# Second expert matmul by row blocks on the four quarters of TensorE, and the first two tiles' work reordered

## The edit

The w2 stage gives each quarter of the array two of the eight blocks of 128 rows of w2 and all 512 output columns, instead of all blocks and 128 columns: eight matmuls of 512 columns for each expert instead of 32 of 128 columns. Each half of a weight piece has a semaphore of its own, and TensorE waits for the halves one after the other, in the w1 stage too. The four partial sums are added by the turn that follows: a matmul with four stacked 32x32 identities in place of the transpose, four of them for 512 columns, after two copies of 256 columns in place of one of 128. The stacked identity is made on VectorE ahead of the stage. One `occupy(2)` becomes `occupy(3)`.

At the start, the k loads of the first two tiles are issued from ScalarE's queue instead of SyncE's; ScalarE does the exponentials of the first half-tile before it copies the second tile's q; and VectorE, not ScalarE, copies the second tile's k.

```diff
--- before.py
+++ after.py
@@ -101,11 +101,12 @@
     slot_m = place("slot_masked", [P, E * (KC * SLOTS + SPE)], tail + 17536)
     pick = place("pick", [P, QUADS, 6, SLOTS], tail + 17536, f32r)
     comb4 = place("combine4", [P, 2, TILES, 2, 2, SLOTS], tail + 21760)
-    so = place("slot_out", [P, P], tail + 26880)
+    so = place("slot_out", [P, D], tail + 21760)
     hid = place("hid", [P, CHUNK], tail + 27392)
     so_t = place("slot_out_t", [P, KC, SLOTS], tail + 27392)
     rmax = place("rmax", [P, 3, NT], tail + 28416)
     rtot = place("rtot", [P, 1], tail + 28672)
+    stack = place("stacked_ident", [P, SLOTS], tail + 26880)
 
 
     wp = place("wp", [P, DFF], early, f32r)
@@ -134,7 +135,7 @@
         q_ld, k_ld = [sem("q_in0"), sem("q_in1")], [sem("k_in0"), sem("k_in1")]
         vv_in = [sem(f"v_in{i}") for i in range(VRING)]
         phi_zeroed, phi_in = sem("phi_zeroed"), sem("phi_in")
-        ring_in = [sem(f"ring_in{i}") for i in range(RING)]
+        ring_in = [[sem(f"ring_in{i}_{half}") for half in range(2)] for i in range(RING)]
         win_in = [sem(f"w_in_in{n}") for n in range(2 * KC)]
         wout_in = [sem(f"w_out_in{n}") for n in range(PARTS)]
         pool_step = sem("pool_step")
@@ -232,6 +233,9 @@
                 b, t = divmod(n, TILES)
                 wait(sp, k_turned, n - 1)
                 for src, dst, landed in ((q, q_in, q_ld), (k, k_in, k_ld)):
+
+                    if n < 2 and dst is k_in:
+                        continue
                     sp.dma_start(dst[0:ROWS[t], n % 2, :, :], src[b, :, t * P:t * P + ROWS[t], :].rearrange(
                         "h p d -> p h d")).then_inc(landed[n % 2], 16)
 
@@ -245,7 +249,7 @@
                 src, dst = piece(n)
                 half = src.shape[1] // 2
                 sp.dma_start(dst[:, i * half:(i + 1) * half, :], src[:, i * half:(i + 1) * half, :])\
-                  .then_inc(ring_in[n % RING], 16)
+                  .then_inc(ring_in[n % RING][i], 16)
 
             def load_piece(n):
                 if n == EARLY_RING:
@@ -406,20 +410,25 @@
                 act.activation(gmax[:, 3:4], gmax[:, 3:4], ACT.Exp)
                 act.activation(soft[:, :, :], soft[:, :, :], ACT.Exp).then_inc(softened, 1)
 
+            for n in range(2):
+                act.dma_start(k_in[:, n, :, :], k[0, :, n * P:(n + 1) * P, :].rearrange("h p d -> p h d"))\
+                   .then_inc(k_ld[n], 16)
             turn_q(0)
             turn_k(0)
             for m in range(LAST):
                 if m % 2 == 0 and 0 <= m // 2 - 2 < NT:
                     copy_out(m // 2 - 2)
-                if m % 2 == 1 and turns_in(m - 1) is not None:
+                if m % 2 == 1 and m > 1 and turns_in(m - 1) is not None:
                     turn_k(turns_in(m - 1))
                 if batch_at(m, SOFT_AT) is not None:
                     soften(batch_at(m, SOFT_AT))
                 if 1 <= m <= UNITS:
                     copy_probs(m - 1)
+                if m == 0:
+                    exps(0)
                 if turns_in(m) is not None:
                     turn_q(turns_in(m))
-                if m < UNITS:
+                if 0 < m < UNITS:
                     exps(m)
 
             act.wait_ge(row_shifted, 1)
@@ -586,6 +595,11 @@
                 if m < UNITS:
                     merge(m)
                     mask(m)
+                if m == 1:
+
+                    dve.wait_ge(k_turned, 2)
+                    dve.tensor_copy(k_t[:, 1, :, :], k_bank(1)[:, :].rearrange("p (a m) -> p a m", m=P))\
+                       .then_inc(k_copied, 1)
                 if m == 4:
                     dve.wait_ge(consts, BATCHES + 4)
                 if output_in(m) is not None:
@@ -653,6 +667,7 @@
                 dve.tensor_copy(comb_t[:, b * SEQ + P * (TILES - 1):(b + 1) * SEQ],
                                 bank[7 - 3 * (b % 2)][:, 0:ROWS[-1]]).then_inc(comb_copied, 1)
 
+            dve.tensor_reduce(stack[:, :], ident[:, :].rearrange("p (j s) -> p s j", s=SLOTS), AX.X, ALU.add)
             split_combine(0)
             split_combine(1)
             dve.wait_ge(ring_used, E)
@@ -669,7 +684,8 @@
                 if b + 2 < BATCHES:
                     split_combine(b + 2)
             dve.wait_ge(ring_used, 2 * E)
-            dve.tensor_copy(so[:, :], bank[2][:, 0:P]).then_inc(so_copied, 1)
+            for i in range(2):
+                dve.tensor_copy(so[:, i * CHUNK:(i + 1) * CHUNK], bank[2][:, i * CHUNK:(i + 1) * CHUNK])                   .then_inc(so_copied, 1)
             dve.wait_ge(so_turned, 1)
             dve.tensor_copy(so_t[:, :, :], bank[3][:, 0:P].rearrange("p (j s) -> p j s", s=SLOTS))\
                .then_inc(so_ready, 1)
@@ -922,8 +938,9 @@
             pe.wait_ge(slot_ready, 1)
             for n in range(E):
                 _, w = piece(n)
-                pe.wait_ge(ring_in[n % RING], 32 * (n // RING + 1))
                 for c in range(KC):
+                    if c % 2 == 0:
+                        pe.wait_ge(ring_in[n % RING][c // 2], 16 * (n // RING + 1))
                     for j in range(QUADS):
                         ins = pe.matmul(bank[0][SLOTS * j:SLOTS * (j + 1), 0:CHUNK], slot_view[:, n, c, :],
                                         w[:, c, j * CHUNK:(j + 1) * CHUNK], start=(n == 0 and c == 0),
@@ -937,20 +954,26 @@
 
             occupy(3, bank[2])
             pe.wait_ge(hid_ready, 1)
+
+
             for n in range(E):
                 _, w = piece(E + n)
-                pe.wait_ge(ring_in[(E + n) % RING], 32 * ((E + n) // RING + 1))
-                for c in range(FC):
+                for i in range(2):
+                    pe.wait_ge(ring_in[(E + n) % RING][i], 16 * ((E + n) // RING + 1))
                     for j in range(QUADS):
-                        ins = pe.matmul(bank[2][SLOTS * j:SLOTS * (j + 1), 0:P], hid_view[:, n, c, :],
-                                        w[:, c, j * P:(j + 1) * P], start=(n == 0 and c == 0),
-                                        stop=(n == E - 1 and c == FC - 1), tile_position=(0, SLOTS * j))
+                        c = QUADS * i + j
+                        ins = pe.matmul(bank[2][SLOTS * j:SLOTS * (j + 1), :], hid_view[:, n, c, :], w[:, c, :],
+                                        start=(n == 0 and i == 0), stop=(n == E - 1 and i == 1),
+                                        tile_position=(0, SLOTS * j))
                 ins.then_inc(ring_used, 1)
                 if n < BATCHES:
                     turn_combine(n)
-            occupy(2, bank[0])
-            pe.wait_ge(so_copied, 1)
-            pe.transpose(bank[3][:, 0:P], so[:, :], ident[:, :]).then_inc(so_turned, 1)
+            occupy(3, bank[0])
+            for c in range(KC):
+                pe.wait_ge(so_copied, c // 2 + 1)
+                ins = pe.matmul(bank[3][:, c * SLOTS:(c + 1) * SLOTS], so[:, c * P:(c + 1) * P], stack[:, :],
+                                start=True, stop=True)
+            ins.then_inc(so_turned, 1)
             occupy(2, bank[0])
             pe.wait_ge(so_ready, 1)
             pe.wait_ge(comb_copied, BATCHES)
```

## The computation

```python
# q, k, v: (4, 8, 576, 64); x: (2304, 512); phi: (512, 32); w1: (8, 512, 1024); w2: (8, 1024, 512)
scores = scale * q @ k.T + bias (masked); attn = softmax(scores); x = attn @ v
...
slot_input = d.T @ x                                # 8 experts x 4 slots = 32 rows
for e in range(8):
    h = np.maximum(slot_input[e] @ w1[e], 0.0)      # 4 x 1024
    slot_out[e] = h @ w2[e]                         # 4 x 512
x = softmax(logits) @ slot_out
...
h = x @ w_in                                        # w_in: (512, 2048)
g = h * np.clip(h + 3.0, 0.0, 6.0) / 6.0
return g @ w_out                                    # w_out: (2048, 512)
```

## Where the time went without the edit

| | |
|---|---|
| three runs | 440.99, 442.54, 442.86 us (median 442.54) |
| profiled execution: its time | 440.78 us |
| its span | 438.9 us |
| TensorE busy | 422.9 us (96%) |
| TensorE's share of the chain that ended last | 87% |
| w2 matmul records (L945) | 512, mean 293 ns, from 184.3 to 208.1 us |
| granted TensorE clock 199 to 201, 203 to 205, 205 to 207, 207 to 209 us | 1.00, 0.82, 0.50, 0.82 |
| DMA traffic 170 to 175, 200 to 210, 220 to 230 us | 209, 395, 35 GB/s |
| last w2 matmul ends, first w_in matmul (L963) starts | 208.4, 209.54 us |
| first w_out matmul (L1004) starts | 217.24 us |
| second w_in half (L963, into "routes") starts | 220.18 us |

### Profiler output for the unedited kernel

The page is one execution under the profiler, slowest core; times in us unless marked ns, Lnnn a source line. Parts: engine busy times, 40 slices in busy tenths (PEclk is TensorE's granted clock), DMA queues, the critical chain, the costliest instruction groups (busy, mean ns, idle before and its releaser), DMA issues.

```text
span 438.9 us, 10447 instructions
## 1 busy us (share of the span) xinstructions
PE 422.9 (96%) x3882; PEld 351.2 (80%) x3882; DVE 230.9 (53%) x697; ACT 212.5 (48%) x601; POOL 69.9 (16%) x112
## 2 busy tenths in 40 slices
PE   7799999999999999997998999999999999999996
PEld 6688888878888876677777888888888888888885
DVE  4458685877678666140454444354444445344442
ACT  3878777777777711000645434433434434443431
POOL 1233133223223302000667000000000000000000
PEclk9999999999999999998999999999999999999999
DMA  9948978797797393999910101010000101010101
GB/s 182 272 128 250 267 220 239 234 262 214 206 285 207 105 348 127 387 386 397 397 50 2 48 1 48 0 48 0 24 24 0 48 0 48 0 48 0 48 1 49
DMA packets 75495, 61.42 MB, mean 140 GB/s; under 512 B 57792, under 2 KB 57792, under 8 KB 75456
## 3 DMA queue, kind: packets, MB, share of 16 engines
q1 hardware_dynamic: 75456, 60.89, 45.7%
HBM read 56.16 MB, written 4.72 MB: 139 GB/s over the span
## 4 chain that ended last, share of the span: by engine, by line
PE 87%; DVE 5%; ACT 4%; issue 2%; DMA 1%; POOL 0%; SPq 0%; DVEq 0%
PE probs_turned L1004 23%; PE out_turned L1004 22%; PE scores L775 7%; PE probs_turned L784 4%; PE scores L945 4%; PE out_turned L800 4%; PE scores L986 4%; PE routes L831 3%; PE scores L928 3%; PE out_turned L804 3%; ACT probs L400 2%; PE turns L815 2%; PE turns L758 2%; PE scores L741 1%; PE turns L748 1%
## 5 line engine op out<-in xcount | busy, mean ns | idle before, releaser
L693 DVE SCALAR_TENSOR_TENSOR g<-u,scores 128x512 f32<-128x512 f32 x72 | 49.5, 688 | 106.8 <-ACT u L438 106.8
L443 ACT ACTIVATE g_hi<-g 128x512 fp32r<-128x512 f32 x72 | 45.5, 632 | 114.5 <-PE out_turned L1004 113.8
L400 ACT ACTIVATE probs<-probs,rowmin 128x128 f32<-128x128 f32 (+1 forms) x160 | 62.0, 391 | 3.5 <-DVE rowmin L511 3.5
L1004 PE MATMUL probs_turned<-w_out_hi,g_hi 128*128 128x512 f32 x144 | 57.2, 397 | 1.5 <-ACT g_hi L443 1.2
L1004 PE MATMUL probs_turned<-w_out_lo,g_hi 128*128 128x512 f32 x144 | 56.9, 395 | 0.0
L1004 PE MATMUL probs_turned<-w_out_hi,g_lo 128*128 128x512 f32 x144 | 56.0, 389 | 0.0
L1004 PE MATMUL out_turned<-w_out_hi,g_hi 128*128 128x512 f32 x144 | 56.0, 389 | 0.0
L1004 PE MATMUL out_turned<-w_out_hi,g_lo 128*128 128x512 f32 x144 | 56.0, 389 | 0.0
L1004 PE MATMUL out_turned<-w_out_lo,g_hi 128*128 128x512 f32 x144 | 56.0, 389 | 0.0
L699 DVE TENSOR_TENSOR g_lo<-g,g_hi 128x512 fp32r<-128x512 f32 x72 | 50.7, 704 | 2.8 <-ACT g_hi L443 2.8
L438 ACT ACTIVATE u<-scores 128x512 f32<-128x512 f32 x72 | 41.9, 581 | 2.1 <-PE scores L986 2.1
(11 more groups left out here) (137 smaller groups left out, 661.8 us busy)
## 6 DMA issues: line engine op xcount, KB each, us to landing
weight_ring<-in_moe_w_dram SPq DMA_DIRECT2D x32, 1024.0 KB, 7.3
out_dram<-y SPq DMA_DIRECT2D x18, 256.0 KB, 2.0
q_in<-in_q_dram SPq DMA_DIRECT2D x16, 256.0 KB, 4.1
k_in<-in_k_dram SPq DMA_DIRECT2D x16, 256.0 KB, 4.4
v_in<-in_v_dram SPq DMA_DIRECT2D x16, 256.0 KB, 3.6
weight_ring<-in_moe_w_in_dram SPq DMA_DIRECT2D x8, 512.0 KB, 12.4
weight_ring<-in_moe_w_out_dram SPq DMA_DIRECT2D x4, 1024.0 KB, 15.2
q_in<-in_q_dram SPq DMA_DIRECT2D x4, 128.0 KB, 4.9
```

What stands on the lines that cost most here:

```text
L400: act.activation(probs[0:R, m % 2, h, :], probs[0:R, m % 2, h, :], ACT.Exp, bias=rowmin[0:R, m % 2, h:h + 1], scale=-1.0, accum_out=rsum[0 ...
L443: act.activation(g_hi[:, p % 2, :], g_sb[:, p % 4, :], ACT.Copy).then_inc(ghi_ready, 1)
L693: dve.scalar_tensor_tensor(out=g_sb[:, p % 4, :], in0=u_sb[:, p % 2, :], scalar=6.0, in1=bank[p % 4], op0=ALU.min, op1=ALU.mult).then_inc( ...
L1004: ins = pe.matmul(bank[4 + kk][:, :], g[:, p % 2, cols], w[:, c, :], start=(p == 0 and i == 0 and a == 0), stop=(p == FPAIRS - 1 and i == ...
```

## Expected

TensorE was taken as the chain for most of the span, with the weight stream fixing what waits for it between 171 and 222 us. The sum was 442.5 - 1.8 - 0.9 = 439.8 us, range 437.2 to 442.2.

## Timing with the edit

Run time stayed within half a per cent, down by 0.38%.

| | before | after |
|---|---|---|
| median | 440.82 us (20 runs) | 439.70 us (20 runs) |
| mean | 441.31 us | 439.65 us |
| lowest to highest | 439.88 to 442.98 us | 438.30 to 440.36 us |
| profiled execution: its time, its span | 440.78, 438.9 us | 440.17, 438.4 us |

The ratio of the mean times is 0.9962, with a 95% interval of 0.9948 to 0.9976: the change makes the kernel 0.4% faster, by the medians 0.25%. Seven of the 20 executions of the kernel before took 2.3 us more than the other thirteen (a median of 442.86 us against 440.59), and none of the kernel after did; this is why the means differ by 1.66 us and the medians by 1.12. Two of the first three runs of the kernel before, the ones shown ahead of the prediction, were among those seven.

The account below looks back on a forecast made before the run.

Parts of the forecast that it names:

- late instructions: w2 stage: TensorE's stops of 1.04 and 2.50 us are missing instructions; a quarter of the records makes them rare.
- fetched behind the saturated weight stream: w2 stage: the missing instructions are fetched behind a weight stream running at 380 to 400 GB/s.
- an expert fall to 1.75 us: w2 stage: with streamed columns unchanged, an expert falls only from 1.95 to about 1.75 us.
- The new turn: After the w2 stage: the turn with two copies and four matmuls gives 0.6 us back.
- unbroken from 171 us: Weight stream: runs without a break between 171 and 222 us, fixing in time everything that waits for it.
- The cut: Before the gated block: w_out's landing and ScalarE's first split limit the block's move to 1.8 us at most.
- the shift stays from there: From the gated block on: TensorE is dense, so the shift of at most 1.8 us stays.
- The start: First 12 us: earlier k issue and new ScalarE order move the whole attention and the stream, 0.9 us.
- The earlier issue: Start: k's loads no longer stand behind q's issue, perhaps 0.4 us.
- the order: Start: ScalarE no longer copies q for 0.60 us ahead of the exponentials TensorE waits for, 0.5 us.
- The way to the other side: Whole kernel: late weights keep the stops, turn and clock drop cost time, 444.5 us; slower by over 0.5%: 0.04.
- The chance of 0.58: Whole kernel: the chance given to faster by over 0.5%; within 0.5% was given 0.38.

## Afterwards

### Why the prediction was right, and where it was not

**The main cause.** The medians fell by 1.1 us, and the w2 part made all of it. In the w2 stage of the kernel before, TensorE stood still for 1.04 and 2.50 us in the middle of an expert and then ran 94 records in 4.49 us at a granted clock down to 0.50. The change writes a quarter of the records for the same columns; the stops and the drop go, and the stage ends at 203.6 us instead of 208.4. With the w2 part alone, both start edits undone, the kernel has the median of the whole change, 439.67 against 439.70 us, from about 440.8. The forecast said late instructions, and that is shown: with the new layout but four times the records the stops come back at the same records with 1.05 and 2.50 us and the kernel takes 441.59 us; with waits for the halves of the weights alone they stay, and the kernel before waits for no semaphore inside an expert. Two more readings fit. The profile's DMA rows of kind "instruction" fall from 26 packets and 0.43 MB to 23 and 0.38 MB with 748 fewer instructions. And 0.43 MB in 26 packets is 16.5 KB in each; 0.05 MB over 748 instructions is about 67 bytes each, so by this estimate a packet holds some 250 instructions, which is 128 matmul records with their 128 loads, the distance between the two stops. The trace of the kernel before has such packets at 195.04, 201.43 and 207.72 us, one every 6.3 to 6.4 us, and TensorE goes on 2.7 and 2.5 us after the start of the first two; 128 records of 128 columns last only 3.70 us. After the change the packets are needed 12 to 16 us apart.

**What of this was not shown.** The forecast said that the instructions are fetched behind the saturated weight stream. That the stream is what makes them late was not tried, and one number speaks against the simple form of it: the packets of the stops took 1.05 and 1.08 us each, at 390 to 405 GB/s of weights, and those at 236 and 431 us, with hardly any traffic, 1.00 and 0.95. If the stream delays them, it does so before they start. The clock drop behind the second stop is no firm companion of it: in four traces with the old number of records it came, in three it did not.

**What the stage gave.** The forecast had an expert fall to 1.75 us; it took 1.85 to 1.90 us, and 1.88 to 1.95 before. The new turn was to cost 0.6 us and cost 1.0. So the stage ended 4.8 us earlier, not 5 to 6. The weight stream was read as unbroken from 171 us; it runs at that rate from 175 to 220 us, which changes nothing here.

**The cut.** The forecast was that most of the 5 us would not reach the end, since ScalarE waits for the first w_out weights and then splits them before it copies wp. Right: 2 MB less to load is worth 3.8 us in the changed kernel and nothing in the kernel before. The size was 1.8 us at most. Measured in the profiled pair, the copy of wp follows the landing by 2.1 us instead of 4.0, which is 1.9; in four more traces with the old w2 layout it follows by 3.3 to 3.6 us, so 1.9 is the upper end of 1.2 to 1.9. In time the w2 part gave 1.1 us of its 1.8.

**What took part of it back.** The forecast said that the shift stays from there. It does not. ScalarE's relu gained 1.40 us, the first w_out matmul 0.46. The first g_lo on VectorE took 1.65 us instead of 0.69, since it now falls on GpSimd's w_lo subtractions, which work on SBUF too; before, GpSimd paused from 215.3 to 217.5 us and g_lo ran in that pause. With one wait that keeps GpSimd back the g_lo takes 0.69 us and the kernel 439.04 us, 0.66 less. The Trainium skill, "SBUF — State Buffer", section "Who interferes with whom", says that a VectorE instruction with two SBUF inputs contends with a GpSimd instruction that reads SBUF; the trace agrees, 1.65 against 0.69 us.

**The start, the step that failed.** The forecast gave it 0.9 us: "The earlier issue gives perhaps 0.4 us and the order 0.5". Together they gave nothing: with the w2 part and the old start the median is 439.67 us, with the new start 439.70. The order gave some 0.4 us, by the mean over three to five traces of the time at which the third tile's k is turned. The earlier issue of k lost that again, with 0.6 to 0.8 by the same measure: k and q of the first tile are loaded side by side, so q, which is needed first, is turned from 4.6 to 4.9 us instead of 4.0 to 4.3, and TensorE stands still for 0.5 to 0.8 us before it. The Trainium skill, "DMA: Bandwidth & Descriptors", section "Issuing engines are not separate DMA queues", says that loads issued from different engines run on the same 16 DMA engines and interleave; q's later landing in all six traces with the moved loads agrees. With GpSimd kept back, two splits moved behind the first relu and k's loads put back, the kernel takes 437.03 us, against 437.95 with the moved loads; that is 0.9 us on six and nine executions.

**The number.** The forecast time of 439.8 us was met at 439.70, but partly by luck. It was 442.54 less 2.7; the kernel before turned out at 440.82 over 20 runs, and the gain at 1.1 in the medians. Two of the three first times lie with the seven executions that took 2.3 us more. With the measured baseline the same reasoning would have said 438.1, 1.6 us below what was measured. The way to the other side was added up as 444.5 us; its terms, 442.5 and 0.6 and 1.8, make 444.9. The chance of 0.58 for more than 0.5% rested on the start's 0.9 us; the measured 0.38% lies in the class that was given 0.38.

**What stays open.** Some executions have the clock at half for 6 to 7 us at the end of attention and take about 2.5 us more. They were 7 of 20 before and none of 20 after, and this is half of the gain in the means: 0.8 of 1.66 us. But with the k loads on ScalarE's queue alone they were five of six, with the reordering alone four of twelve, with the w2 part alone two of twelve, and in one kernel with both start edits two of nine. So whether the change prevents them isn't shown. What decides it was not found. The Trainium skill, "TensorE: Matmul & The Clock Gate", Part 1, says that the point at which the clock rises at a kernel's start varies from run to run; the traces agree, with 1.16 to 2.01 us for the first scores. It bears on the start alone.

### What to carry to other kernels

Where a stage of small matmuls stops with nothing named, count records between the stops: a distance that repeats in different layouts points to instructions, and fewer, wider matmuls for the same columns remove it. Before pricing what a faster engine gains, find the next event that it can't move, here a landing DMA, and look at which engines then do their work at the same time. A load that is moved to another queue runs beside the one that is needed first and can delay it; and a baseline of three executions can miss by more than the change is worth, here by 1.7 us where the change gave 1.1.

### What the runs showed of the hardware

- Packets of 16,384 bytes of kind "instruction" came every 6.3 to 6.4 us in the w2 stage; 128 matmul records with their loads took 3.70 us, and TensorE stood still for the rest.
- A stop of 2.50 us was followed by a granted clock of 0.50 in four traces (94 records in 4.41 to 4.49 us) and not in three others (2.82 us), at the same records and with the same stop.
- The granted clock fell to 0.50 for 6 to 7 us in a stretch where TensorE had not stood still for more than 0.4 us, in two of the traces, and in the others not.
- A VectorE subtraction of 128x512 with both operands in SBUF took 0.69 us alone and 0.71 to 1.82 us beside GpSimd subtractions of 1.4 us each, 1.65 in the place that the first w_out matmul waited for; `g`, with one operand in SBUF, took 0.69 us beside them too.
